# Turning the second feed-forward's down product: w_out stationary, 512 tokens moving, two sets of accumulator banks

## The chip, the cores and the metric

The kernel runs on one core of a Trainium2 chip. The metric is the device time of one execution in microseconds (us), less is better. The time before is the median of three runs; the profile is one more execution, taken by the hardware profiler. In the profile PE is TensorE (PEld its weight loads), DVE is VectorE, ACT is ScalarE, POOL is GpSimd and SP is SyncE, whose queue issues the output DMAs.

## What is computed

Three stages follow one another. An attention-like recurrence with decay runs over four sequences of 768 positions, eight heads of 48. Its output x (3072 tokens x 384) goes through a first feed-forward, `((x @ w1) * (x @ w2)) @ w3 @ w_out`. The second feed-forward is the stage that the change touches:

```python
def _moe2_ref(x, w_in, w_out):          # x 3072 x 384, w_in 384 x 2048, w_out 2048 x 384
    h = x @ w_in
    relu6 = np.clip(h + 3.0, 0.0, 6.0)
    g = h * relu6 / 6.0
    return (g @ w_out).astype(np.float32)
```

Every fp32 operand of the feed-forwards is split in a high and a low part of type fp32r, and a product is the sum of three matmuls: high by high, one operand's high by the other's low, and the reverse.

## The kernel before, in words

A tile is 512 tokens (`TOK`): 128 positions of each of the four sequences. There are six tiles (`STEPS`), 0 to 5 (`LAST`). The attention rounds and most of the first feed-forward are interleaved on TensorE up to about 411 us; then the last tile of the first feed-forward runs alone (L674 up, L687 down), and from about 467 us on the second feed-forward runs alone to the end.

**The second feed-forward.** For each tile there are sixteen chunks of 128 hidden units (`KF2`, index f). `up(s, t, f)` (L861 to L875, matmuls on L873) makes h for one chunk, with hidden units on partitions and the 512 tokens as columns: nine matmuls of 512 moving columns (three chunks of the 384 dims by three parts) into bank `hb[f % 2]`. ScalarE and VectorE then make g: ACT `gt = relu(h + 3)` (L980), DVE `graw = min(gt, 6) * h` (L1073), ACT `gh = high part` (L984), DVE `gl = graw - gh` (L1075). gh and gl have two buffers (f % 2), graw and gt one. `down(s, f)` (L877 to L898, matmuls on L893) adds this chunk's contribution to the output: for each of the four groups of 128 tokens (b), gh or gl of these tokens is the stationary operand (128 x 128) and 384 columns of w_out (woh, wol) move, three parts each. That is twelve matmuls of 384 columns a chunk, into four accumulators `oacc` of 128 tokens x 384 dims: `HB[0]`, `HB[1]`, `PT` and `bank[0]`. One step on TensorE is `up(f)` followed by `down(f - 1)`, by `two_tiles` (L900): the down of the last chunk of a tile stands behind the first up of the next tile. There are 96 downs. The last one (`halves`) waits for g in two halves of 256 tokens, so that its first two token groups can start early.

**Order and waits.** Each engine runs its own program and waits on semaphores. TensorE waits ahead of a down for `dve_gl` and `act_gh` of that chunk; ahead of the first down of a tile it waits until the four accumulators of the tile before were evicted (`act_o`, `dve_o`), and ahead of the very first until ScalarE has copied the first feed-forward's last result out of the banks (`act_y2`, L736). `outs` on ScalarE (L999) evicts the accumulators of b = 0, 1, 2 into `osb` when `pe_o` says that each is complete, VectorE's `outs` (L1092) evicts b = 3. SyncE (L842 to L845) sends each `osb[:, b, :]` (192 KB, 128 rows of 1,536 bytes) to `out` when it is there. `osb` has one buffer: the next tile's evictions wait for `out_done`.

The second feed-forward's very first group, `up(0, 0, 0)`, runs among the last downs of the first feed-forward (L911, L912).

Of the kernel before, what the change touches and what calls it, by code (L numbers as in the profile page):

```python
# [6 lines left out]
FP32 = mybir.dt.float32  # L7
FP32R = mybir.dt.float32r
U8 = mybir.dt.uint8
ALU = mybir.AluOpType  # L10
ACT = mybir.ActivationFunctionType

P = 128
B, H, S, D = 4, 8, 768, 48
T = P
STEPS = S // T
# [90 lines left out]
def program(nc, rkT, wT, rk, vp, u, w12, w3T, wo, w_in, w_out2, out):  # L107
# [81 lines left out]
    zl = [room(f"zl{t}", [P, KD, TOK], FP32R, z_at[t] + size_z) for t in range(2)]  # L189
    osb = room("osb", [P, B, DM], FP32, wf_at + 2 * size_z)  # L190
    g_at = x_at[LAST % 2]
# [3 lines left out]
    gl = room("gl", [P, 2, TOK], FP32R, g_at + 4 * TOK * 4)  # L195
    assert wf_at + 2 * size_z + B * DM * 4 <= y2_at
    assert g_at + 6 * TOK * 4 <= x_at[0]
# [5 lines left out]
    pa, pb = bank[KD], bank[KD + 1]  # L203
    oacc = [HB[:, 0, :], HB[:, 1, :], PT[:, :], bank[0][:, :]]
    hb = [pa, pb]
# [44 lines left out]
    def is_int(x):  # L250
        return isinstance(x, int)
# [553 lines left out]
    def _(sync):  # L805
# [36 lines left out]
        with sync.Fori(0, STEPS) as i:  # L842
            for b in range(B):
                sync.wait_ge(*((act_o, (B - 1) * i + b + 1) if b < B - 1 else (dve_o, i + 1)))
                sync.dma_start(out[bass.ds(i * T + b * S, T), :], osb[:, b, :]).then_inc(out_done, 16)  # L845
        sync.wait_ge(out_done, 16 * B * STEPS)


    @block.tensor
    def _(pe):  # L850
# [25 lines left out]

        def down(s, f):  # L877

            if is_int(s) and s == 0 and f % 2 == 0:
                pe.wait_ge(dve_wo, f // 2 + 1)  # L880
            if f == 0 and is_int(s) and s == 0:
                pe.wait_ge(act_y2, KD * STEPS)
            elif f == 0:
                pe.wait_ge(act_o, (B - 1) * s)
                pe.wait_ge(dve_o, s)
            for b in range(B):
                halves = is_int(s) and s == LAST and f == KF2 - 1
                if b == 0 or halves and b == B // 2:
                    pe.wait_ge(dve_gl, KF2 * s + f + 1 + (b > 0))
                    pe.wait_ge(act_gh, KF2 * s + f + 1 + (b > 0))  # L890
                cols = slice(b * T, (b + 1) * T)
                for part in range(3):
                    last = nc.tensor.matmul(oacc[b][:, 0:DM], (gh, gl, gh)[part][:, f % 2, cols],  # L893
                                            (woh, woh, wol)[part][:, f, :], start=(f == 0 and part == 0),
                                            stop=(f == KF2 - 1 and part == 2))
                if f == KF2 - 1 and b < B - 1:
                    last.then_inc(pe_o, 1)
            last.then_inc(pe_g, 1)  # L898

        def two_tiles(s, first):  # L900
            for t in range(2):
                for f in range(KF2):
                    if not (first and t == 0 and f == 0):
                        up(s + t, t, f)
                    if f:
                        down(s + t, f - 1)
                    elif not (first and t == 0):
                        down(s + t - 1, KF2 - 1)

# [4 lines left out]
        with pe.Fori(1, STEPS // 2) as i:  # L914
            two_tiles(2 * i, False)
        down(LAST, KF2 - 1)


    @block.scalar
    def _(act):  # L920
# [77 lines left out]

        def outs(s):  # L999

            if not (is_int(s) and s == 0):
                act.wait_ge(out_done, 16 * B * s)
            for b in range(B - 1):
                act.wait_ge(pe_o, (B - 1) * s + b + 1)
                nc.scalar.activation(osb[:, b, :], oacc[b][:, 0:DM], ACT.Copy, scale=1.0 / 6.0).then_inc(act_o, 1)

        def two_tiles(s, first, last):
            for t in range(2):
                for f in range(KF2):
                    (f2_halves if last and t == 1 and f == KF2 - 1 else f2)(s + t, f)  # L1010
                    if f == 0 and first and t == 0:
                        act_y2_out(act, LAST)
                    elif f == 0:
                        outs(s + t - 1)
                    if first and t == 0 and f < KF2 // 2 - 2:
                        wo_hi(f + 2)
                    if 4 <= f < 4 + KD and not (last and t == 1):
                        z_hi(s + t + 1, 1 - t, f - 4)
# [4 lines left out]
        two_tiles(STEPS - 2, False, True)  # L1023
        outs(LAST)


    @block.vector
    def _(dve):
# [62 lines left out]

        def outs(s):  # L1092

            if not (is_int(s) and s == 0):
                dve.wait_ge(out_done, 16 * B * s)
            dve.wait_ge(pe_g, KF2 * (s + 1))
            nc.vector.tensor_scalar(osb[:, B - 1, :], oacc[B - 1][:, 0:DM], 1.0 / 6.0, None,
                                    ALU.mult).then_inc(dve_o, 1)

        def two_tiles(s, first, last):  # L1100
            for t in range(2):
                for f in range(KF2):
                    (f2_halves if last and t == 1 and f == KF2 - 1 else f2)(s + t, f)
                    if f == 0 and not (first and t == 0):
                        outs(s + t - 1)
                    if first and t == 0 and f < KF2 // 2 - 2:
# [7 lines left out]
        two_tiles(STEPS - 2, False, True)  # L1114
        outs(LAST)

# [92 lines left out]
```

## Time and profile before

| | |
|---|---|
| runs | 871.54, 872.44, 873.52 us |
| median | 872.44 us |
| the profiled execution's own time | 873.13 us |
| its span, first to last instruction | 871.0 us |
| TensorE busy | 840.4 us (96%), weight loads 704.9 us |
| VectorE, ScalarE, GpSimd busy | 499.1, 339.7, 110.3 us |
| granted TensorE clock, mean | 0.998 |

A timeline row has the start in us from the span's start, the duration in us, the engine, the line, the operation and its tiles (out <- in), and in brackets the idle time ahead of it with what ended that. Matmuls are pipelined: one starts while the row of the one before still lasts, so "busy 100%" doesn't say how fast they follow each other. That is read from the distance between two starts. A short delay between matmuls doesn't appear as idle time either.

### The profile page before, as it was taken

The numbers are of one execution on the slowest core, as the hardware profiler recorded it, in microseconds if no ns is written. First come the engines' busy times: TensorE is split into PE (matmuls) and PEld (weight loads), VectorE is DVE, ScalarE is ACT, GpSimd is POOL, SyncE is SP. The second block draws the span as 40 slices with busy tenths as digits, with TensorE's granted clock in tenths as the row PEclk, the third lists the DMA queues.
The fourth block names the chain that finished last, engine by engine and source line by source line (L and its number), as shares of the span: only waits on it lengthen the run. The fifth ranks groups of instructions, "written<-read, shape, count | busy, mean of one in ns | idle before, by whom it ended". The sixth has DMA issues, their size and how long they took to land.

```text
span 871.0 us, 19382 instructions
## 1 busy us (share of the span) xinstructions
PE 840.4 (96%) x8368; PEld 704.9 (81%) x8368; DVE 499.1 (57%) x651; ACT 339.7 (39%) x664; POOL 110.3 (13%) x86
## 2 busy tenths in 40 slices
PE   3989989999999999999999999999999999999998
PEld 1556777787787787787888999999999999999997
DVE  5899888797797797782354533333433433333332
ACT  2344463552552552552344423323323333323322
POOL 1102313323323322421000000000000000000000
PEclk9999999999999999999999999999999999999999
DMA  8754134143143142104002001001001001000001
GB/s 337 282 153 117 33 86 102 39 95 83 47 106 80 39 117 69 50 26 162 22 1 108 1 1 37 2 1 37 1 1 37 1 1 37 0 0 30 7 0 36
DMA packets 12846, 51.81 MB, mean 59 GB/s; under 512 B 1792, under 2 KB 4992, under 8 KB 11040
## 3 DMA queue, kind: packets, MB, share of 16 engines
q1 hardware_dynamic: 12336, 48.63, 19.1%
q10 hardware_dynamic: 432, 2.03, 0.6%
q8 instruction: 61, 1.00, 0.5%
q14 instruction: 17, 0.14, 0.1%
HBM read 45.94 MB, written 4.72 MB: 58 GB/s over the span
## 4 chain that ended last, share of the span: by engine, by line
PE 75%; DVE 20%; issue 3%; ACT 1%; DMA 1%; DVEq 0%; ACTq 0%
PE bank L873 23%; PE bank L674 15%; PE HB L893 12%; DVE X L479 9%; PE bank L893 6%; PE PT L893 6%; PE bank L687 5%; DVE XR L562 2%; PE HB L316 2%; DVE T L483 2%; PE HB L297 1%; DVE XR L608 1%; DVE ab L714 1%; DVE xl L503 1%; PE bank L761 1%
## 5 line engine op out<-in xcount | busy, mean ns | idle before, releaser
L1073 DVE SCALAR_TENSOR_TENSOR graw<-gt,bank 128x512 f32<-128x512 f32 x95 | 65.3, 688 | 179.9 <-ACT gt L980 179.9
L980 ACT ACTIVATE gt<-bank 128x512 f32<-128x512 f32 x95 | 56.7, 597 | 188.4 <-PE bank L873 188.4
L674 PE MATMUL bank<-xh,w12h 128*128 128x512 f32 x288 | 115.0, 399 | 0.1
L674 PE MATMUL bank<-xh,w12l 128*128 128x512 f32 x288 | 114.9, 399 | 0.0
L873 PE MATMUL bank<-zh,wil 128*128 128x512 f32 x288 | 114.0, 396 | 0.0
L674 PE MATMUL bank<-xl,w12h 128*128 128x512 f32 x288 | 113.8, 395 | 0.0
L873 PE MATMUL bank<-zl,wih 128*128 128x512 f32 x288 | 113.7, 395 | 0.0
L873 PE MATMUL bank<-zh,wih 128*128 128x512 f32 x288 | 111.9, 389 | 0.0
L1075 DVE TENSOR_TENSOR gl<-graw,gh 128x512 fp32r<-128x512 f32 x95 | 65.8, 692 | 66.3 <-ACT gh L984 66.3
L984 ACT ACTIVATE gh<-graw 128x512 fp32r<-128x512 f32 x95 | 60.1, 632 | 72.0 <-DVE graw L1073 72.0
L479 DVE TENSOR_TENSOR X<-X,T 128x1024 f32<-128x1024 f32 x60 | 83.2, 1386 | 2.5
L725 POOL TENSOR_TENSOR abl<-ab,abh 128x512 fp32r<-128x512 f32 x40 | 56.7, 1419 | 216.3 <-ACT abh L720 216.3
L893 PE MATMUL HB<-woh,gh 128*128 128x384 f32 x192 | 65.3, 340 | 0.2 <-DVE gl L1089 0.2
L893 PE MATMUL HB<-wol,gh 128*128 128x384 f32 x192 | 65.4, 341 | 0.0
L893 PE MATMUL HB<-woh,gl 128*128 128x384 f32 x192 | 64.8, 338 | 0.0
L714 DVE TENSOR_TENSOR ab<-bank,a_sb 128x512 f32<-128x512 f32 x48 | 33.0, 687 | 54.9 <-PE bank L674 54.9
L674 PEld LDWEIGHTS bank<-xh,w12h 128*128 128x128 f32 x288 | 54.1, 188 | 12.0 <-issue 0.3
L674 PEld LDWEIGHTS bank<-xh,w12l 128*128 128x128 f32 x288 | 54.1, 188 | 11.8
L674 PEld LDWEIGHTS bank<-xl,w12h 128*128 128x128 f32 x288 | 54.1, 188 | 11.4
L873 PEld LDWEIGHTS bank<-zh,wil 128*128 128x128 f32 x288 | 54.0, 187 | 11.5
L761 PE MATMUL bank<-wo_sb,w 128*128 128x384 f32 x128 | 48.4, 527 | 13.6 <-DMA wo_sb<-in_wo 13.6
L873 PEld LDWEIGHTS bank<-zl,wih 128*128 128x128 f32 x288 | 54.0, 188 | 9.1
(122 smaller groups left out, 1536.5 us busy)
## 6 DMA issues: line engine op xcount, KB each, us to landing
nrk<-in_rk SPq DMA_DIRECT2D x11, 768.0 KB, 7.2
X<-in_rkT SPq DMA_DIRECT2D x20, 384.0 KB, 6.6
nv<-in_vp SPq DMA_DIRECT2D x12, 512.0 KB, 4.0
out_y<-osb SPq DMA_DIRECT2D x24, 192.0 KB, 1.9
W<-in_wT SPq DMA_DIRECT2D x22, 192.0 KB, 3.2
w<-in_w3T SPq DMA_DIRECT2D x8, 512.0 KB, 7.8
w12raw<-in_w SPq DMA_DIRECT2D x3, 1024.0 KB, 11.8
wiraw<-in_w_in SPq DMA_DIRECT2D x1, 3072.0 KB, 9.9
```

Of the source, the lines that this page charges most:

```text
L479: return nc.vector.tensor_tensor(here, here, products(size), ALU.mult)
L674: last = nc.tensor.matmul((pa if kind == "a" else pb)[:, :], lhs, (xh, xl, xh)[part][par][:, kk, :], start=(i == 0), stop=(i == UP // 2 - 1))
L687: last = nc.tensor.matmul(acc[n3][:, :], lhs, (abh, abl, abh)[part][:, at, :], start=(f == 0 and part == 0), stop=(f == KF - 1 and part == 2))
L714: nc.vector.tensor_tensor(ab[:], pb[:, :], a_sb[:], ALU.mult).then_inc(dve_ab, 1)
L725: nc.gpsimd.tensor_tensor(abl[:, at, :], ab[:], abh[:, at, :].bitcast(FP32), ALU.subtract).then_inc(pool_lo, 1)
L761: last = nc.tensor.matmul(acc[it % KD][:, 0:DM], w3[it][:, jt, :], wo_sb[:, jt, :], start=(jt == 0), stop=(jt == KF - 1))
L873: last = nc.tensor.matmul(hb[f % 2][:, :], (wih, wih, wil)[part][:, kk, f * P:(f + 1) * P], (zh, zl, zh)[part][t][:, kk, :], start=(i == 0 ...
L893: last = nc.tensor.matmul(oacc[b][:, 0:DM], (gh, gl, gh)[part][:, f % 2, cols], (woh, woh, wol)[part][:, f, :], start=(f == 0 and part == ...
L980: nc.scalar.activation(gt[:], hb[f % 2][:, :], ACT.Relu, bias=3.0).then_inc(act_t, 1)
L984: nc.scalar.activation(gh[:, f % 2, :], graw[:], ACT.Copy).then_inc(act_gh, 1)
L1073: nc.vector.scalar_tensor_tensor(graw[:], gt[:], 6.0, hb[f % 2][:, :], ALU.min, ALU.mult).then_inc(dve_g, 1)
L1075: nc.vector.tensor_tensor(gl[:, f % 2, :], graw[:], gh[:, f % 2, :].bitcast(FP32), ALU.subtract).then_inc(dve_gl, 1)
```

## The change

The down product is turned round. In `down(s, t, f)` a 128 x 128 block of w_out (128 hidden units by 128 output dims, n3 = 0, 1, 2) is stationary, and gh or gl of all 512 tokens moves: three blocks by three parts, nine matmuls of 512 columns in place of twelve of 384. The accumulators are three of 128 dims x 512 tokens, so `osb` and the output in memory have dims on partitions; the host turns the output back after the launch. The accumulators have two sets: HB[0], HB[1], PT for even tiles (t = 0), bank[0], bank[1], bank[2] for odd ones (t = 1). So the first down of a tile waits for the evictions of two tiles ago; the wait for `act_y2` moves from tile 0 to tile 1. ScalarE evicts two accumulators of 512 columns, VectorE the third. The last down is done in two halves of 256 tokens: nine matmuls of 256 columns for the first half, then nine for the second, and an accumulator is complete only in the second. SyncE sends three DMAs of 256 KB a tile (128 rows of 2,048 bytes) in place of four of 192 KB.

```diff
--- before.py
+++ after.py
@@ -187,13 +187,13 @@
     z_at = (x_at[0], wf_at)
     zh = [room(f"zh{t}", [P, KD, TOK], FP32R, z_at[t]) for t in range(2)]
     zl = [room(f"zl{t}", [P, KD, TOK], FP32R, z_at[t] + size_z) for t in range(2)]
-    osb = room("osb", [P, B, DM], FP32, wf_at + 2 * size_z)
+    osb = room("osb", [P, KD, TOK], FP32, wf_at + 2 * size_z)
     g_at = x_at[LAST % 2]
     gt = room("gt", [P, TOK], FP32, g_at)
     graw = room("graw", [P, TOK], FP32, g_at + TOK * 4)
     gh = room("gh", [P, 2, TOK], FP32R, g_at + 2 * TOK * 4)
     gl = room("gl", [P, 2, TOK], FP32R, g_at + 4 * TOK * 4)
-    assert wf_at + 2 * size_z + B * DM * 4 <= y2_at
+    assert wf_at + 2 * size_z + KD * TOK * 4 <= y2_at
     assert g_at + 6 * TOK * 4 <= x_at[0]
 
     bank = [nc.alloc_psum_tensor(f"bank{i}", [P, 512], FP32) for i in range(KD + 2)]
@@ -201,7 +201,8 @@
     PT = nc.alloc_psum_tensor("PT", [P, 512], FP32)
     acc = bank[0:KD]
     pa, pb = bank[KD], bank[KD + 1]
-    oacc = [HB[:, 0, :], HB[:, 1, :], PT[:, :], bank[0][:, :]]
+
+    oacc = [[HB[:, 0, :], HB[:, 1, :], PT[:, :]], [x[:, :] for x in acc]]
     hb = [pa, pb]
 
     def sem(name):
@@ -840,10 +841,10 @@
         for q in range(1, 4):
             sync.dma_start(woraw[:, 4 * q:4 * q + 4, :], w_out2[:, 4 * q:4 * q + 4, :]).then_inc(wo2_in[q], 16)
         with sync.Fori(0, STEPS) as i:
-            for b in range(B):
-                sync.wait_ge(*((act_o, (B - 1) * i + b + 1) if b < B - 1 else (dve_o, i + 1)))
-                sync.dma_start(out[bass.ds(i * T + b * S, T), :], osb[:, b, :]).then_inc(out_done, 16)
-        sync.wait_ge(out_done, 16 * B * STEPS)
+            for n3 in range(KD):
+                sync.wait_ge(*((act_o, (KD - 1) * i + n3 + 1) if n3 < KD - 1 else (dve_o, i + 1)))
+                sync.dma_start(out[bass.ds(i * KD + n3, 1)].rearrange("a p t -> (a p) t"), osb[:, n3, :]).then_inc(out_done, 16)
+        sync.wait_ge(out_done, 16 * KD * STEPS)
 
 
     @block.tensor
@@ -874,27 +875,29 @@
                                         (zh, zl, zh)[part][t][:, kk, :], start=(i == 0), stop=(i == 3 * KD - 1))
             last.then_inc(pe_h, 1)
 
-        def down(s, f):
+
+        def down(s, t, f):
 
             if is_int(s) and s == 0 and f % 2 == 0:
                 pe.wait_ge(dve_wo, f // 2 + 1)
-            if f == 0 and is_int(s) and s == 0:
+            if f == 0 and is_int(s) and s == 1:
                 pe.wait_ge(act_y2, KD * STEPS)
-            elif f == 0:
-                pe.wait_ge(act_o, (B - 1) * s)
-                pe.wait_ge(dve_o, s)
-            for b in range(B):
-                halves = is_int(s) and s == LAST and f == KF2 - 1
-                if b == 0 or halves and b == B // 2:
-                    pe.wait_ge(dve_gl, KF2 * s + f + 1 + (b > 0))
-                    pe.wait_ge(act_gh, KF2 * s + f + 1 + (b > 0))
-                cols = slice(b * T, (b + 1) * T)
-                for part in range(3):
-                    last = nc.tensor.matmul(oacc[b][:, 0:DM], (gh, gl, gh)[part][:, f % 2, cols],
-                                            (woh, woh, wol)[part][:, f, :], start=(f == 0 and part == 0),
-                                            stop=(f == KF2 - 1 and part == 2))
-                if f == KF2 - 1 and b < B - 1:
-                    last.then_inc(pe_o, 1)
+            elif f == 0 and not is_int(s):
+                pe.wait_ge(act_o, (KD - 1) * (s - 1))
+                pe.wait_ge(dve_o, s - 1)
+            halves = 2 if is_int(s) and s == LAST and f == KF2 - 1 else 1
+            for half in range(halves):
+                pe.wait_ge(dve_gl, KF2 * s + f + 1 + half)
+                pe.wait_ge(act_gh, KF2 * s + f + 1 + half)
+                cols = slice(half * TOK // halves, (half + 1) * TOK // halves)
+                for n3 in range(KD):
+                    dims = slice(n3 * P, (n3 + 1) * P)
+                    for part in range(3):
+                        last = nc.tensor.matmul(oacc[t][n3][:, cols], (woh, woh, wol)[part][:, f, dims],
+                                                (gh, gl, gh)[part][:, f % 2, cols], start=(f == 0 and part == 0),
+                                                stop=(f == KF2 - 1 and part == 2 and half == halves - 1))
+                    if f == KF2 - 1 and half == halves - 1 and n3 < KD - 1:
+                        last.then_inc(pe_o, 1)
             last.then_inc(pe_g, 1)
 
         def two_tiles(s, first):
@@ -903,9 +906,9 @@
                     if not (first and t == 0 and f == 0):
                         up(s + t, t, f)
                     if f:
-                        down(s + t, f - 1)
+                        down(s + t, t, f - 1)
                     elif not (first and t == 0):
-                        down(s + t - 1, KF2 - 1)
+                        down(s + t - 1, 1 - t, KF2 - 1)
 
 
         up(0, 0, 0)
@@ -913,7 +916,7 @@
         two_tiles(0, True)
         with pe.Fori(1, STEPS // 2) as i:
             two_tiles(2 * i, False)
-        down(LAST, KF2 - 1)
+        down(LAST, 1, KF2 - 1)
 
 
     @block.scalar
@@ -996,13 +999,13 @@
                 act.wait_ge(dve_g, KF2 * s + f + 1 + half)
                 nc.scalar.activation(gh[:, f % 2, cols], graw[:, cols], ACT.Copy).then_inc(act_gh, 1)
 
-        def outs(s):
+        def outs(s, t):
 
             if not (is_int(s) and s == 0):
-                act.wait_ge(out_done, 16 * B * s)
-            for b in range(B - 1):
-                act.wait_ge(pe_o, (B - 1) * s + b + 1)
-                nc.scalar.activation(osb[:, b, :], oacc[b][:, 0:DM], ACT.Copy, scale=1.0 / 6.0).then_inc(act_o, 1)
+                act.wait_ge(out_done, 16 * KD * s)
+            for n3 in range(KD - 1):
+                act.wait_ge(pe_o, (KD - 1) * s + n3 + 1)
+                nc.scalar.activation(osb[:, n3, :], oacc[t][n3], ACT.Copy, scale=1.0 / 6.0).then_inc(act_o, 1)
 
         def two_tiles(s, first, last):
             for t in range(2):
@@ -1011,7 +1014,7 @@
                     if f == 0 and first and t == 0:
                         act_y2_out(act, LAST)
                     elif f == 0:
-                        outs(s + t - 1)
+                        outs(s + t - 1, 1 - t)
                     if first and t == 0 and f < KF2 // 2 - 2:
                         wo_hi(f + 2)
                     if 4 <= f < 4 + KD and not (last and t == 1):
@@ -1021,7 +1024,7 @@
         with act.Fori(1, STEPS // 2 - 1) as i:
             two_tiles(2 * i, False, False)
         two_tiles(STEPS - 2, False, True)
-        outs(LAST)
+        outs(LAST, 1)
 
 
     @block.vector
@@ -1089,20 +1092,19 @@
                 nc.vector.tensor_tensor(gl[:, f % 2, cols], graw[:, cols], gh[:, f % 2, cols].bitcast(FP32),
                                         ALU.subtract).then_inc(dve_gl, 1)
 
-        def outs(s):
+        def outs(s, t):
 
             if not (is_int(s) and s == 0):
-                dve.wait_ge(out_done, 16 * B * s)
+                dve.wait_ge(out_done, 16 * KD * s)
             dve.wait_ge(pe_g, KF2 * (s + 1))
-            nc.vector.tensor_scalar(osb[:, B - 1, :], oacc[B - 1][:, 0:DM], 1.0 / 6.0, None,
-                                    ALU.mult).then_inc(dve_o, 1)
+            nc.vector.tensor_scalar(osb[:, KD - 1, :], oacc[t][KD - 1], 1.0 / 6.0, None, ALU.mult).then_inc(dve_o, 1)
 
         def two_tiles(s, first, last):
             for t in range(2):
                 for f in range(KF2):
                     (f2_halves if last and t == 1 and f == KF2 - 1 else f2)(s + t, f)
                     if f == 0 and not (first and t == 0):
-                        outs(s + t - 1)
+                        outs(s + t - 1, 1 - t)
                     if first and t == 0 and f < KF2 // 2 - 2:
                         wo_lo(f + 2)
                     if 4 <= f < 4 + KD and not (last and t == 1):
@@ -1112,7 +1114,7 @@
         with dve.Fori(1, STEPS // 2 - 1) as i:
             two_tiles(2 * i, False, False)
         two_tiles(STEPS - 2, False, True)
-        outs(LAST)
+        outs(LAST, 1)
 
 
     @block.gpsimd
@@ -1202,7 +1204,9 @@
         a = np.ascontiguousarray(laid[name])
         arrays["in_" + name] = a
         args.append(nc.dram_tensor("in_" + name, a.shape, mybir.dt.from_np(a.dtype), kind="ExternalInput").ap())
-    out = nc.dram_tensor("out_y", (NTOK, DM), FP32, kind="ExternalOutput").ap()
+    out = nc.dram_tensor("out_y", (STEPS * KD, P, TOK), FP32, kind="ExternalOutput").ap()
     program(nc, *args, out)
     result = run_bass_kernel_spmd(nc, [arrays], core_ids=[0])
-    return result.results[0]["out_y"]
+
+    turned_out = result.results[0]["out_y"].reshape(STEPS, KD, P, B, T)
+    return np.ascontiguousarray(turned_out.transpose(3, 0, 4, 1, 2)).reshape(NTOK, DM)
```

## Rows read from the trace of the kernel before

**Rows 1.** The page: busy PE, and TensorE's granted clock, in 40 slices of the span.

```profile
PE   3989989999999999999999999999999999999998
...
PEclk9999999999999999999999999999999999999999
```

**Rows 2.** Windows: stretch, length, then busy us (instructions) of PE, PEld, DVE, ACT, POOL; clock; DMA.

```profile
471.54:862.98 391.44, 391.44 (x1964) 354.52 (x1963) 145.18 (x212) 132.11 (x222) 0.00 (x0) 1.00 0.03 11
862.98:871.00 8.02, 4.62 (x25) 3.98 (x23) 2.07 (x5) 2.83 (x7) 0.00 (x0) 0.99 0.27 98
```

**Rows 3.** Timeline of PE, one step: down from 641.08, up from 643.19.

```profile
641.08 0.33 PE L893 MATMUL HB<-woh,gh 128*128 128x384 f32 x1
...
642.15 0.33 PE L893 MATMUL PT<-woh,gh 128*128 128x384 f32 x1
...
643.19 0.39 PE L873 MATMUL bank<-zh,wih 128*128 128x512 f32 x1
...
643.42 0.40 PE L873 MATMUL bank<-zl,wih 128*128 128x512 f32 x1
...
643.89 0.39 PE L873 MATMUL bank<-zh,wih 128*128 128x512 f32 x1
...
645.27 0.33 PE L893 MATMUL HB<-woh,gh 128*128 128x384 f32 x1
```

**Rows 4.** Timeline of PE: first matmul of an up, 92 steps apart.

```profile
475.72 0.39 PE L873 MATMUL bank<-zh,wih 128*128 128x512 f32 x1
...
860.90 0.39 PE L873 MATMUL bank<-zh,wih 128*128 128x512 f32 x1
```

**Rows 5.** Timeline of PE: 512-column matmuls in four unbroken groups of nine, first and next group's first.

```profile
459.24 0.39 PE L687 MATMUL bank<-abh,wfh 128*128 128x512 f32 x1
...
467.40 0.39 PE L873 MATMUL bank<-zh,wih 128*128 128x512 f32 x1
```

**Rows 6.** Timeline of PE: 512-column matmuls, second, seventh and fourteenth after a stop.

```profile
388.35 0.39 PE L674 MATMUL bank<-xl,w12h 128*128 128x512 f32 x1
...
389.50 0.39 PE L674 MATMUL bank<-xh,w12h 128*128 128x512 f32 x1
...
391.09 0.39 PE L674 MATMUL bank<-xl,w12h 128*128 128x512 f32 x1
```

**Rows 7.** Timeline: first and last link of the chain that makes g, same step.

```profile
641.28 0.60 ACT L980 ACTIVATE gt<-bank 128x512 f32<-128x512 f32 x1 [2.20 <-PE bank L873]
...
643.30 0.69 DVE L1075 TENSOR_TENSOR gl<-graw,gh 128x512 fp32r<-128x512 f32 x1 [0.70 <-ACT gh L984]
```

**Rows 8.** Timeline: evictions at the end of tile 0.

```profile
534.32 0.85 ACT L1005 ACTIVATE osb<-HB 128x384 f32<-128x384 f32 x2
...
535.05 0.55 DVE L1097 TENSOR_SCALAR osb<-bank 128x384 f32<-128x384 f32 x1
```

**Rows 9.** ScalarE's and VectorE's 128x512 instructions that read a bank (line L736; page, part 5).

```profile
L736 ACT ACTIVATE y<-bank x15: 592/597/606, 162.8 to 425.7; 128x512 f32<-128x512 f32 x15
...
L1073 DVE SCALAR_TENSOR_TENSOR graw<-gt,bank 128x512 f32<-128x512 f32 x95 | 65.3, 688 | 179.9 <-ACT gt L980 179.9
```

**Rows 10.** Timeline: the last down and the end.

```profile
865.41 0.44 PE L893 MATMUL HB<-woh,gh 128*128 128x384 f32 x1 [0.17 <-DVE gl L1089]
...
865.69 0.34 PE L893 MATMUL HB<-woh,gl 128*128 128x384 f32 x1
...
866.30 0.95 ACT L1005 ACTIVATE osb<-HB 128x384 f32<-128x384 f32 x2 [1.09 <-PE HB L893]
...
866.97 2.10 SPq L845 DMA_DIRECT2D out_y<-osb  x4
...
867.88 0.56 DVE L1097 TENSOR_SCALAR osb<-bank 128x384 f32<-128x384 f32 x1 [2.18 <-PE bank L893]
```

**Rows 11.** DMA view of 866 to 871 us: GB/s in 40 slices of 0.125 us.

```profile
GB/s 0 0 0 0 0 0 0 0 0 0 0 0 0 0 184 381 332 344 295 283 356 381 344 246 332 344 369 369 234 356 381 381 307 74 0 0 0 0 0 0
```

**Rows 12.** Timeline of PE: eight 128-column matmuls with weight loads of their own.

```profile
59.77 1.06 PE L305 MATMUL HB<-ident,X 128*128 128x128 f32 x8 [1.34 <-DVE AS L489]
```

## The prediction, made before the changed kernel was run

> **What bounds the kernel now.** I read the page first: TensorE is at 9 tenths in almost every slice, with the clock at 9 tenths or more throughout [rows 1]. Then the windows: in the second feed-forward, the only stage that the change touches, TensorE is busy 391.44 of 391.44 us, the clock is at its upper level (2.4 GHz, 1.00), VectorE has 145 us of work and ScalarE 132 [rows 2]. So this stage takes as long as its matmuls take to follow one another, and the question is the distance between two starts, since a busy share of 100% doesn't show it. The chain that makes g doesn't bound it: h of a chunk is complete shortly after 641.08, gt begins at 641.28 and gl ends at 643.30 + 0.69 = 643.99 [rows 7], and the down that needs it begins at 645.27 [rows 3], 1.28 us later. At the end of the kernel there is a short stretch of another kind, 8.02 us with TensorE busy for 4.62 of them [rows 2]: last chain, last down, evictions, output DMAs.
>
> **The cadence of a step.** From the first matmul of one up to that of 92 steps later it is 860.90 - 475.72 = 385.18 us, so a step of 21 matmuls takes 4.187 us [rows 4]. Every tile boundary in between is in it, and 92 times the single step read below gives the same, so no boundary costs anything. In that step the up takes 645.27 - 643.19 = 2.08 us for nine matmuls, 0.231 each [rows 3]; the down has the rest, 2.107 us for twelve. The last six of a down are 0.173 apart (642.15 to 643.19), the first six 0.178 (641.08 to 642.15) [rows 3]. At their best, 36 matmuls of 512 columns take 8.16 us, 0.2267 each [rows 5]. The difference between 0.2267 and 0.1733 is 0.0533 us for 128 columns, just 2.4 columns a ns; what is left of each is 0.0133 us that doesn't depend on the width. So a matmul costs its columns at the full clock and a fixed 13.3 ns, and on top the FF2 steps lose 2.08 - 2.04 = 0.040 us in each up and 2.107 - 2.080 = 0.027 in each down, which I call the excess. Something like it follows a stop of TensorE in the stage before: five gaps take 1.15 us there (0.230 each), the next seven 1.59 (0.227) [rows 6]. I don't know its cause.
>
> **The change part by part.**
>
> Columns: 12 x 384 = 4,608 before, 9 x 512 = 4,608 after. Nothing is gained there.
>
> Instructions: three matmuls and three weight loads fewer in each down. With the fixed cost of 13.3 ns that is 0.040 us a down: 2.080 becomes 2.040. The excess is the unknown. The nearest row is the excess of the same product's first six matmuls, which I keep: a new down takes 2.040 + 0.027 = 2.067 us. The ends: all nine behave as in the up, whose form is the same (2.08, gain 0.027 a down), or none has an excess, as in rows 5 (2.040, gain 0.067). There are 96 downs, 95 of them whole: 95 x 0.040 = 3.8 us, with ends 95 x 0.027 = 2.6 and 95 x 0.067 = 6.4.
>
> Here a rule of the Trainium skill speaks against the change ("TensorE: Matmul & The Clock Gate", section "Back-to-back issue gap"): a matmul that follows another takes its columns at 2.4 GHz and only 2.5 ns more. By it three matmuls fewer would save 7.5 ns a down, an estimate of 0.7 us in all. The rows stand against it with 13.3 ns where every matmul has a weight load of its own.
>
> Two sets of banks: the first down of a tile no longer waits for the evictions of the tile before. They are over in time already: at the boundary ScalarE evicts two accumulators from 534.32 on, VectorE its own at 535.05 for 0.55 us [rows 8], and ScalarE's third (0.48) is done by about 535.7, while the next down comes one up (2.08) and a bit after 534.3, at about 536.4. Worth nothing. The same holds for the wait for the first feed-forward's copies, which moves to tile 1: TensorE goes from the up that begins at 467.40 [rows 5] into tile 0's first down without a stop.
>
> Evictions in the middle: ScalarE makes two of 512 columns (0.60 each [rows 9]) instead of three of 384 (0.48 each), VectorE one of 0.69 [rows 9] instead of 0.55. ScalarE ends 0.2 us earlier, VectorE 0.14 later, and both have until the next gt and graw, more than 1 us after. Cost nothing; if the 1.28 us of slack were gone, each would count five times, once a boundary. SP sends 15 DMAs instead of 20 for tiles 0 to 4, with the same bytes and a tile's time (67 us) for them.
>
> The end: this is where the change costs. Before, token group 0 is complete after three matmuls of the last down: first start 865.41, second 865.69 [rows 10], ScalarE begins at 866.30, SP issues the first output DMA at 866.97. After, an accumulator is complete only when its second half is: the first one with the twelfth matmul of 256 columns. No row has that width. Its gap is bounded by 0.12 (106.7 ns of columns and the fixed cost) and 0.173 (384 columns); eight matmuls of 128 columns take 1.06 us [rows 12], some 0.11 to 0.12 each, so the weight load, not the columns, sets that gap, and half way from there to 0.173 is 0.14, which I take. The twelfth starts at 865.69 + 10 x 0.14 = 867.09; its result reaches ScalarE after 0.38 (before it was 0.43, for a longer matmul), the eviction takes 0.60, the DMA's issue 0.20: 868.27, or 1.3 us later than 866.97. Behind that, the last tile's 0.786 MB leave in one unbroken stream from 867.75 to 870.25 [rows 11], 0.8 us behind the first issue; so the DMA engines set the end, and the later first issue moves all of it. The third accumulator is ready in time for that (18th matmul at 867.9, VectorE until about 869.0, data from 870.0 on for 0.8 us, against a stream until 871.5). The end costs 1.3 us; with 0.173 it is 1.6, and with 0.12 and a stream at the slices' best rate (0.786 MB at 381 GB/s, 2.06 us in place of 2.4) it is 0.75.
>
> **The sum.** -3.8 + 1.3 = -2.5 us. The profiled execution took 873.13 (span 871.0 and 2.1 around it), which is 0.69 above the median of 872.44; the difference goes on the median: 869.9 us. A measurement of this kernel tells some 0.2% from no change, 1.74 us: below 870.70 is faster, above 874.18 slower.
>
> **The rivals.** (a) The excess fills the down as it fills the up. For it: nine matmuls of 512 columns in FF2 have always taken 2.08 us. Against it: the down's last six never had it. 2.6 - 1.3 = 1.3 us faster, 871.1: no change by the bound. (b) The excess goes from the down, as the same form runs in the first feed-forward's last tile [rows 5]. Against it: the up of the same steps has it. 6.4 - 1.3 = 5.1, 867.3. (c) The fixed cost isn't one of the instruction but grows with the columns (0.226 over 512 and 0.173 over 384 differ by only 2% a column), and only a sliver of it is saved: 95 x 0.0075 = 0.7 saved, 1.3 lost, 873.0. That is the skill's rule above in this kernel's terms; against it stand rows 3 and 5. (d) The slower side: each down matmul pays the worst gap of the up. Two gaps from 643.42 to 643.89 take 0.47 [rows 3], 0.235 each; the stationary blocks now come from the large w_out tiles and the moving columns from g, which VectorE has just written. 9 x 0.235 = 2.115, 0.008 more than 2.107: 95 x 0.008 = 0.8 lost and 1.3 at the end, 874.5. It decides as soon as the mean gap in a down is over 0.2325 (2.093 a down). Against it: the up's mean is 0.231 with the same kinds of tiles. That the change doesn't do what it says I see no way to: instruction counts fix it.
>
> **How the numbers follow.** Forecast 0.57, (a) 0.20, (b) 0.11, (c) 0.05, (d) 0.07. The forecast with its end's worst price (1.6) is still 2.2 faster. Faster: 0.57 + 0.11 = 0.68; same: 0.20 + 0.05 = 0.25; slower: 0.07. The range goes from (b)'s 867.3 to 872.2, which takes in (a) with the dear end (871.4) and some scatter of the runs (half a us either way); outside are (c), (d) and the half of (b) below its centre, 0.17 together.
>
> **What would show it.** The line of the down has 873 matmuls, 855 of them 128x512; the step, over 92 steps, is 4.147 us (a: 4.160; b: 4.120; c: 4.180; d: 4.195), with the up still 2.08 and, in a down, the last three gaps at 0.227 and the first six together some 0.03 longer than six times that. No idle TensorE at the boundaries; gl ready 1.2 us or more ahead of its down. At the end: 256-column matmuls 0.12 to 0.17 apart, first output DMA about 2.9 us after the first matmul of the last down (1.56 before), and a stream of 2.1 to 2.5 us behind it. The prediction is wrong if the up's cadence changes too, if a wait on `act_o` or `dve_o` shows, or if the end costs more than 2 us.

## The result: 9.3 us faster, most of it from a cost that the prediction kept

The changed kernel takes 864.11 us (median of 5 runs, 861.91 to 864.26), the kernel before 873.45 us in the same session (median of 5, 871.54 to 873.74). The ratio is 0.9894, 95% interval 0.9883 to 0.9905: 1.1% faster, 9.3 us, where 2.5 us were forecast and the range ended at 867.3. In a later session the same kernel came to 862.51 against 872.70, ratio 0.9888 (0.9870 to 0.9906).

The page of the kernel after, part 1 (busy us, share, instructions): 279 matmuls and as many weight loads fewer, and TensorE's busy share at 96% as before.

```profile
PE 828.9 (96%) x8089; PEld 664.9 (77%) x8089; DVE 499.9 (58%) x651; ACT 338.6 (39%) x658; POOL 110.3 (13%) x86
```

The timeline of TensorE after: the first matmul of an up 91 steps apart, and one step between.

```profile
477.69 0.39 PE L874 MATMUL bank<-zh,wih 128*128 128x512 f32 x1
...
640.89 0.39 PE L874 MATMUL bank<-zh,wih 128*128 128x512 f32 x1
...
642.93 0.39 PE L896 MATMUL HB<-gh,woh 128*128 128x512 f32 x1
...
644.97 0.39 PE L874 MATMUL bank<-zh,wih 128*128 128x512 f32 x1
...
848.97 0.39 PE L874 MATMUL bank<-zh,wih 128*128 128x512 f32 x1
```

From 477.69 to 848.97 it is 371.28 us for 91 steps, which is 4.080 a step, against 4.187 [rows 4]. The down takes 2.04 us instead of 2.107, and the up, which was not touched, takes 2.04 instead of 2.08 [rows 3]: all eighteen matmuls of a step start 0.2267 apart, as in [rows 5]. The page's group of the up's third part, before and after, shows it as well: its matmuls last 396 ns on average before and 389 after.

```profile
L873 PE MATMUL bank<-zh,wil 128*128 128x512 f32 x288 | 114.0, 396 | 0.0
...
L874 PE MATMUL bank<-zh,wil 128*128 128x512 f32 x288 | 112.0, 389 | 0.0
```

The end of the kernel after, in the timeline:

```profile
853.44 0.38 PE L896 MATMUL bank<-gh,woh 128*128 128x256 f32 x1 [0.23 <-DVE gl L1092]
...
853.66 0.28 PE L896 MATMUL bank<-gl,woh 128*128 128x256 f32 x1
...
854.85 0.28 PE L896 MATMUL bank<-gh,wol 128*128 128x256 f32 x1
...
855.23 1.09 ACT L1008 ACTIVATE osb<-bank 128x512 f32<-128x512 f32 x2 [1.99 <-PE bank L896]
...
855.57 0.28 PE L896 MATMUL bank<-gh,wol 128*128 128x256 f32 x1
855.95 0.69 DVE L1100 TENSOR_SCALAR osb<-bank 128x512 f32<-128x512 f32 x1 [2.23 <-PE bank L896]
856.00 1.51 SPq L846 DMA_DIRECT2D out_y<-osb  x3
```

And the DMA view of 855 to 860 us, GB/s in 40 slices of 0.125 us, which answers to [rows 11]:

```profile
GB/s 0 0 0 0 0 0 0 0 0 0 0 0 0 0 115 311 442 344 393 360 426 344 410 344 442 361 328 442 344 426 360 99 0 0 0 0 0 0 0 0
```

The 256-column matmuls are 0.12 apart (854.85 is the twelfth, ten gaps behind 853.66). The first output DMA is issued 2.56 us after the first matmul of the last down, 1.56 before [rows 10], and the stream behind it takes 18 slices instead of 20, at up to 442 GB/s. From that first matmul to the end of the span it is 6.35 us, 5.59 before: the end costs 0.76 us.

The account of the two profiled executions: the span fell by 11.2 us (871.0 to 859.8). From the up at 467.40 [rows 5] (465.45 after) to the first matmul of the last down it is 398.01 us before and 387.99 after, 10.0 less; the end takes 0.76 more; the other 1.95 lie ahead of the stage, which the change doesn't touch. In the eleven experiments this up starts anywhere between 464.9 and 467.8 us, so that part is scatter, and it is why the medians, not the two profiles, give the gain.

### The profile page after: what moved, and what is told of

It is laid out like the page before. It is cut to its first block, busy times and chain, and to the rows that moved or that the text cites. A ratio compares the mean times of both kernels' runs of the same rounds, so it can differ in the third digit from the quotient of the medians.

```text
span 859.8 us, 18794 instructions
## 1 busy us (share of the span) xinstructions
PE 828.9 (96%) x8089; PEld 664.9 (77%) x8089; DVE 499.9 (58%) x651; ACT 338.6 (39%) x658; POOL 110.3 (13%) x86
## 4 chain that ended last, share of the span: by engine, by line
PE 75%; DVE 20%; issue 3%; ACT 1%; DMA 1%; DVEq 0%; ACTq 0%
PE bank L874 23%; PE bank L675 15%; PE bank L896 11%; DVE X L480 9%; PE HB L896 8%; PE bank L688 5%; PE PT L896 4%; DVE XR L563 2%; PE HB L298 2%; PE HB L317 2%; DVE T L484 2%; DVE XR L609 1%; DVE ab L715 1%; DVE xl L504 1%; PE PT L351 1%
## 5 line engine op out<-in xcount | busy, mean ns | idle before, releaser
L874 PE MATMUL bank<-zh,wil 128*128 128x512 f32 x288 | 112.0, 389 | 0.0
L874 PEld LDWEIGHTS bank<-zh,wil 128*128 128x128 f32 x288 | 54.0, 188 | 11.2
L874 PEld LDWEIGHTS bank<-zh,wih 128*128 128x128 f32 x288 | 54.0, 188 | 11.2
L404 ACT ACTIVATE XR<-X 128x1024 f32<-128x1024 f32 x24 | 25.5, 1061 | 87.9 <-DVE X L480 87.9
L896 PE MATMUL bank<-gh,woh 128*128 128x512 f32 (+1 forms) x147 | 56.6, 385 | 0.2 <-DVE gl L1092 0.2
```

Source lines behind the costliest of these rows:

```text
L874: last = nc.tensor.matmul(hb[f % 2][:, :], (wih, wih, wil)[part][:, kk, f * P:(f + 1) * P], (zh, zl, zh)[part][t][:, kk, :], start=(i == 0 ...
L896: last = nc.tensor.matmul(oacc[t][n3][:, cols], (woh, woh, wol)[part][:, f, dims], (gh, gl, gh)[part][:, f % 2, cols], start=(f == 0 and p ...
```

## Experiments

Three theories for the excess, the 0.067 us a step that went with the change. **P, pace**: matmuls with a weight load each, one every 0.199 us on average, come faster than something can feed them; every 0.227 us they don't. **O, orientation**: the weight loads of before read g, which ScalarE and VectorE write meanwhile. Later, **M, mix**: matmuls lose time behind a change of width, from 384 to 512 columns or back. The step times below are those that repeat over the stage of each run's trace. A gap is the distance from one matmul's start to the next; gaps in ns are from the trace's starts, of which the rows show two decimals. A gap is called flat where it has no excess: 226.7 ns at 512 columns, 173.3 at 384. But for the two runs of the end, each experiment is a single execution, so its step says more than its time. The edits are shown shortened, some lines of them in words.

**Orientation against the rest.** The first run keeps twelve matmuls of 384 columns and swaps the operands; the second keeps nine of 512 and swaps them back.

```diff
 kernel before, first run:
-nc.tensor.matmul(oacc[b][:, 0:DM], (gh, gl, gh)[part][:, f % 2, cols], (woh, woh, wol)[part][:, f, :], ...
+nc.tensor.matmul(oacc[b][:, 0:DM], (woh, woh, wol)[part][:, f, b % KD * P:(b % KD + 1) * P], (gh, gl, gh)[part][:, f % 2, 0:DM], ...
 changed kernel, second run:
+wide = [w[:].rearrange("p k d -> p (k d)") for w in (woh, woh, wol)]; at = min(f, KF2 - 2) * DM
-nc.tensor.matmul(oacc[t][n3][:, cols], (woh, woh, wol)[part][:, f, dims], (gh, gl, gh)[part][:, f % 2, cols], ...
+nc.tensor.matmul(oacc[t][n3][:, cols], (gh, gl, gh)[part][:, f % 2, dims], wide[part][:, at + cols.start:at + cols.stop], ...
```

> From the kernel before, with the operands of each down matmul swapped but count and width kept: twelve matmuls of 384 columns, a block of w_out stationary, 384 of the 512 tokens moving (one token group in four is left out, the fourth accumulator repeats the first block of dims). Theory P (pace: the excess comes when matmuls and weight loads come as fast as 21 in 4.1 us, too fast for what feeds TensorE): the orientation means nothing, step 4.18 to 4.19 us, as before. Theory O (orientation: weight loads that read g, which ScalarE and VectorE write in the same step, cost the excess): step 4.120 us, ups 2.040, downs 2.080.

> From the changed kernel, with the operands swapped back but count and width kept: nine matmuls of 512 columns, g of a token group stationary, 512 columns of w_out (one chunk's 384 and 128 of the next) moving; the result is not the reference's product, and the fourth token group is left out. Theory P: step 4.080 us, no excess. Theory O: the excess is back, step 4.12 to 4.15 us, up at 2.08.

The timeline of TensorE, first run (w_out stationary, 384 columns), up from 642.38, down from 644.46:

```profile
642.38 0.39 PE L873 MATMUL bank<-zh,wih 128*128 128x512 f32 x1
...
644.46 0.33 PE L893 MATMUL HB<-gh,woh 128*128 128x384 f32 x1
...
646.56 0.39 PE L873 MATMUL bank<-zh,wih 128*128 128x512 f32 x1
```

Second run (g stationary, 512 columns), up from 641.31, down from 643.35:

```profile
641.31 0.39 PE L874 MATMUL bank<-zh,wih 128*128 128x512 f32 x1
...
643.35 0.39 PE L898 MATMUL HB<-woh,gh 128*128 128x512 f32 x1
...
645.39 0.39 PE L874 MATMUL bank<-zh,wih 128*128 128x512 f32 x1
```

The first has the step of the kernel before, 4.187 us, with its gaps to within a ns; the second the step of the kernel after, 4.080. They took 872.65 and 862.64 us, with 874.27 for the kernel before beside them. So turning the product round is worth nothing by itself; the widths and counts that come with it are all. Theory O fell.

**Waits.** From the kernel before, static blocks take the place of g as stationary operand, once with the waits for g and once without.

```diff
-(gh, gl, gh)[part][:, f % 2, cols]
+(wih, wil, wih)[part][:, 0, cols]
 only in the run without waits:
-if b == 0 or halves and b == B // 2:
-    pe.wait_ge(dve_gl, KF2 * s + f + 1 + (b > 0))
-    pe.wait_ge(act_gh, KF2 * s + f + 1 + (b > 0))
```

> From the kernel before, the down reads blocks of the first weights (written long ago) in place of gh and gl, and its waits for gh and gl are gone; twelve of 384 columns stay. The output leaves g out. Theory P: if the feed is held up by the wait, which lets TensorE's queue run short, the excess goes or shrinks (4.120 to 4.15 us a step); if it is the mere rate of instructions, it stays at 4.187. Theory O: 4.120 us.

> As the run without waits, but the waits for gh and gl stay. The output leaves g out. Theory P: 4.187 us, as before. Theory O: 4.120 us, since no weight load reads g.

The timeline of the run without waits, one step:

```profile
643.54 0.39 PE L873 MATMUL bank<-zh,wih 128*128 128x512 f32 x1
...
645.62 0.33 PE L890 MATMUL HB<-woh,wih 128*128 128x384 f32 x1
...
647.73 0.39 PE L873 MATMUL bank<-zh,wih 128*128 128x512 f32 x1
```

Both runs have 4.187 us a step and the same gaps (873.01 and 872.91 us). Neither the wait for g ahead of the down nor what fills the stationary operand has a part in the excess. (How far TensorE's program runs ahead once the wait is gone, no row shows.) What stayed was the mere rate, or the mix of widths.

**Rate against mix.** One run makes everything faster and uniform: the up moves 384 tokens too. The other has the rate of the changed kernel, nearly, and a mix: one block of dims of three moves 384 tokens.

```diff
 kernel before, first run:
-nc.tensor.matmul(hb[f % 2][:, :], ..., (zh, zl, zh)[part][t][:, kk, :], ...
+nc.tensor.matmul(hb[f % 2][:, 0:DM], ..., (zh, zl, zh)[part][t][:, kk, 0:DM], ...
 changed kernel, second run:
+cols = slice(half * TOK // halves, min((half + 1) * TOK // halves, TOK if n3 else DM))
```

> From the kernel before: the up moves 384 of the 512 tokens too (the last 128 tokens of h are left out), so that all 21 matmuls of a step have 384 columns and come faster than in any run so far. Theory P (pace: matmuls and loads come faster than something can feed them; 0.199 us each is too fast, 0.227 isn't): the excess stays or grows, step over 3.70 us. Theory M (mix: a change of width between consecutive matmuls costs the excess over the next six to nine of them): no excess, 21 x 0.1733 = 3.640 us.

> From the changed kernel: the first of the three blocks of dims moves 384 columns instead of 512 (the last 128 tokens of 128 dims are left out): 15 matmuls of 512 and 3 of 384, two changes of width a step, at a mean pace of 0.218 us. Flat it would be 15 x 0.2267 + 3 x 0.1733 = 3.920 us. Theory M: 3.95 to 4.00, with the gaps after each change of width as in the kernel before (229, 233, 236 ... after 384 to 512). Theory P: 3.920, or at most a third of the excess of before (0.02).

All at 384, the timeline from the middle of a down (643.95, its fifth matmul) over the next up:

```profile
643.95 0.33 PE L893 MATMUL HB<-woh,gl 128*128 128x384 f32 x1
...
645.34 0.33 PE L873 MATMUL bank<-zh,wih 128*128 128x384 f32 x1
...
646.90 0.33 PE L893 MATMUL HB<-woh,gh 128*128 128x384 f32 x1
```

Eight gaps in 1.39 us and nine in 1.56, 0.173 each: away from the tile boundaries a step is 3.640 us, flat (the mean over the stage is 3.648: at four of the five tile boundaries two gaps are some 0.26 and 0.25 us; VectorE's eviction ends 0.35 us ahead of the first of them, so that the shorter steps leave the evictions too little time there is likely, and not shown). The kernel took 821.17 us. The pace was higher than ever and the excess was gone: theory P fell. The mixed run, a step from one down to the next:

```profile
641.19 0.33 PE L897 MATMUL HB<-gh,woh 128*128 128x384 f32 x1
...
641.71 0.40 PE L897 MATMUL HB<-gh,woh 128*128 128x512 f32 x1
...
643.10 0.39 PE L874 MATMUL bank<-zh,wih 128*128 128x512 f32 x1
...
645.15 0.33 PE L897 MATMUL HB<-gh,woh 128*128 128x384 f32 x1
```

Its step is 3.960 us, 0.040 over flat (3.920), and the loss sits where the width went from 384 to 512: six matmuls from 641.71 take 1.39 instead of 1.36, while the up's nine take 2.044 (2.08 in the kernel before), only the first gap, 0.231, being longer than flat. The three narrow ones lose 3 ns together. The gaps aren't the forecast ones: 241, 224, 231, 236, 228, 233 ns in place of 229, 233, 236 and so on. Three matmuls of another width among eighteen are enough to bring a loss back. Theory M holds in place, sign and sum.

**The number of changes of width.** The same matmuls as in the run without waits, with half and with three times the changes.

```diff
 two ups, then two downs:
-for f in range(KF2):  up(f); down(f - 1)
+for f in range(0, KF2, 2):  up(f); up(f + 1); down(f - 1); down(f)
 three of the up, four of the down, in turns:
+turns(up(f), down(f - 1))      # up yields after every 3 matmuls, down after every 4
```

> From the run with static blocks in place of gh and gl and no wait for them: two ups, then two downs, so the same matmuls with half as many changes of width. Theory M: the excess falls to half or so, 4.153 us a step (range 4.145 to 4.165), and the later matmuls of each group of 18 or 24 are flat at 226.7 and 173.3 ns. Theory P: 4.187, unchanged.

> From the run with static blocks in place of gh and gl and no wait for them: the nine matmuls of the up and the twelve of the down take turns, three of 512 columns and four of 384, so the same matmuls with six changes of width a step instead of two. Theory M (each change of width costs over the matmuls behind it): the excess grows with the changes but each group is too short to pay all of it; by the first gaps seen after a change (171, 175, 178, 185 and 229, 233, 236 ns) a group of four costs 16 ns and one of three 18 ns more than flat, 3 x 34 = 0.10 us a step against 0.067 before: 4.22 us (4.20 to 4.26). If a change costs its whole 27 or 40 ns however short the group, 4.32. Rival (the excess belongs to something else that comes once a step, such as the semaphore signals or the switch of tiles): 4.187, unchanged.

Two and two: down from 641.82, second down from 643.93, up from 646.01, second up from 648.09, down again at 650.13.

```profile
641.82 0.33 PE L890 MATMUL HB<-woh,wih 128*128 128x384 f32 x1
...
643.93 0.33 PE L890 MATMUL HB<-woh,wih 128*128 128x384 f32 x1
...
646.01 0.39 PE L873 MATMUL bank<-zh,wih 128*128 128x512 f32 x1
...
648.09 0.39 PE L873 MATMUL bank<-zh,wih 128*128 128x512 f32 x1
...
650.13 0.33 PE L890 MATMUL HB<-woh,wih 128*128 128x384 f32 x1
```

The first down of a pair takes 2.11 us, the second 2.08; the first up 2.08, the second 2.04. A pair of steps takes 8.307 us, 4.153 each, to the ns what half the excess gives. This is the clearest reading of the cause: the first group after a change of width pays, the second doesn't. (The run's time, 872.93 us, hides it: here a tile's first down follows the last down of the tile before at once and waits for its evictions, 4.0 us in five boundaries.)

In turns of three and four, the timeline:

```profile
639.99 0.40 PE L873 MATMUL bank<-zh,wih 128*128 128x512 f32 x1
...
640.69 0.33 PE L892 MATMUL HB<-woh,wih 128*128 128x384 f32 x1
...
641.40 0.40 PE L873 MATMUL bank<-zh,wih 128*128 128x512 f32 x1
...
644.23 0.40 PE L873 MATMUL bank<-zh,wih 128*128 128x512 f32 x1
```

The step is 4.24 us (639.99 to 644.23), so the excess is 0.120 where it was 0.067: the step is in the range given (4.20 to 4.26) and far from the 4.32 that whole prices of 27 and 40 ns a change would give. Four narrow ones after a change lose 13 ns (168, 178, 185, 176), three wide ones 27 (237, 233, 236). The run's 896.74 us are mostly of other making: TensorE stopped at five tile boundaries for evictions (9.7 us in all, 1.9 each) and once for the first feed-forward's copies (1.1), and behind each boundary's stop the clock was at its lower level for a while, as in the windows view (columns as in [rows 2]; the 0.50 is the clock, 1.2 GHz):

```profile
538.50:541.00 2.50, 2.50 (x9) 2.22 (x8) 0.00 (x0) 0.00 (x0) 0.00 (x0) 0.50 0.68 242
```

In the same stretch of the timeline three gaps of 512 columns take 1.28 us and four of 384 take 1.28:

```profile
539.02 0.63 PE L873 MATMUL bank<-zh,wih 128*128 128x512 f32 x1
...
540.30 0.53 PE L892 MATMUL HB<-woh,wil 128*128 128x384 f32 x1
...
541.58 0.44 PE L873 MATMUL bank<-zh,wih 128*128 128x512 f32 x1
```

That is 427 and 320 ns, just their columns at 1.2 GHz. At the lower level neither the fixed 13.3 ns nor the loss behind a change of width shows, so both are prices of the upper one.

**One set of banks.** The changed kernel with the wait of the kernel before.

```diff
-oacc = [[HB[:, 0, :], HB[:, 1, :], PT[:, :]], [x[:, :] for x in acc]]
+oacc = [[HB[:, 0, :], HB[:, 1, :], PT[:, :]]] * 2
-if f == 0 and is_int(s) and s == 1:
-    pe.wait_ge(act_y2, KD * STEPS)
-elif f == 0 and not is_int(s):
-    pe.wait_ge(act_o, (KD - 1) * (s - 1))
-    pe.wait_ge(dve_o, s - 1)
+if f == 0 and not (is_int(s) and s == 0):
+    pe.wait_ge(act_o, (KD - 1) * s)
+    pe.wait_ge(dve_o, s)
```

> The changed kernel with one set of accumulators (HB[0], HB[1], PT) for all tiles and the wait for the evictions of the tile just before, as in the kernel before. All theories: step 4.080 us, no stop at a tile boundary, no difference in time beyond the scatter (861.9 to 864.3 so far). If the two sets are worth something, each of five boundaries is longer than 4.080.

The first tile boundary in its timeline:

```profile
531.91 0.39 PE L874 MATMUL bank<-zh,wih 128*128 128x512 f32 x1
531.96 1.07 ACT L1006 ACTIVATE osb<-HB 128x512 f32<-128x512 f32 x2
...
532.70 0.68 DVE L1098 TENSOR_SCALAR osb<-PT 128x512 f32<-128x512 f32 x1
...
533.95 0.39 PE L894 MATMUL HB<-gh,woh 128*128 128x512 f32 x1
```

The evictions end by 533.38, 0.57 us ahead of the down that waits for them. The gaps run on at 226 and 227 ns across this boundary and three others; at the one near 729.6 us three gaps are 237, 233 and 230 ns, 0.02 us in all, with the evictions as early as here. The kernel took 863.09 us, inside the scatter of the changed one. The second set is worth nothing that these numbers can show.

**The end.** The changed kernel again, and a version whose last down finishes the first block of dims before it starts the others.

```diff
-for half in range(halves):
-    wait for half; for n3 in range(KD): three matmuls of 256 columns
+for n3 in range(KD):
+    n3 == 0: for each half: wait for it, three matmuls of 256 columns
+    n3 > 0: three matmuls of 512 columns
```

> The changed kernel as it is, once more, beside the next run. All theories: 861.9 to 864.3 us, step 4.080; first matmul of the last down to the end of the span 6.3 to 6.4 us, of which 2.56 us to the first output DMA's issue.

> The changed kernel with the last down in another order: the first block of dims in two halves of 256 tokens (six matmuls of 256 columns), then the second and third block with all 512 tokens (six of 512), so the first accumulator is complete after six matmuls in place of twelve. Theory: the stream of output DMAs begins with its first issue, so the end shortens by six gaps of 0.12 us, 0.7 us (0.4 to 0.8, if the second and third DMA come too late for an unbroken stream), the rest stays: 0.08% of the time, which the timing may not tell, but the end read from the profile does (5.6 to 6.0 us in place of 6.36). Rival: the end is set by the third accumulator, whose completion moves by less than 0.1 us: the end is unchanged.

The second version's end:

```profile
854.21 0.39 PE L898 MATMUL bank<-gh,woh 128*128 128x256 f32 x1 [0.23 <-DVE gl L1094]
...
855.03 0.40 PE L898 MATMUL bank<-gh,woh 128*128 128x512 f32 x1
...
855.29 1.23 ACT L1010 ACTIVATE osb<-bank 128x512 f32<-128x512 f32 x2 [1.29 <-PE bank L898]
...
856.07 1.82 SPq L846 DMA_DIRECT2D out_y<-osb  x3
...
856.69 0.69 DVE L1102 TENSOR_SCALAR osb<-bank 128x512 f32<-128x512 f32 x1 [2.20 <-PE bank L898]
```

Its DMA view of 855 to 860 us, GB/s in slices of 0.125 us:

```profile
GB/s 0 0 0 0 0 0 0 0 0 0 0 0 0 0 0 295 344 442 328 344 426 361 426 360 410 360 99 262 360 426 360 410 262 17 0 0 0 0 0 0
```

The first output DMA goes out 1.86 us after the first matmul, 0.70 earlier than in the changed kernel. From 854.21 to the end of the span (860.0) it is 5.8 us against 6.4 for the changed kernel in the same session, so in the changed kernel the stream's start sets the end: the third accumulator's eviction begins 2.48 us after the first matmul of the last down, no earlier to speak of than before (2.51). Of the 0.70 us at the start 0.56 reach the end, because the stream has a dip now (99 and 262 GB/s from 858.25 on). The third eviction ends at 857.38, and data come 0.8 us behind an issue, so by this estimate the third DMA's data begin just then. The times can't tell the two versions apart: 862.24 against 862.51 us (ratios to before 0.9877, interval 0.9860 to 0.9893, and 0.9888).

## Why the prediction was wrong, step by step

**What bounds the kernel** held: the stage is the distance between matmuls' starts, nothing waits, and the slack of the g chain didn't matter.

**The fixed cost** held. The term of 13.3 ns a matmul beside its columns, the same at each width, gave 3.8 us for 285 matmuls fewer in 95 downs. Three widths now show it: 226.7 ns at 512, 173.3 at 384 (all-384 run), 120 at 256 (last down), each its columns at 2.4 GHz and 13.3. So rival (c) is out. (The transposes of [rows 12], 128 columns wide, follow each other at 108 to 110 ns, where the sum would give 67; the price holds from 256 columns on, at the upper clock.) The Trainium skill's 2.5 ns over the columns ("TensorE: Matmul & The Clock Gate", "Back-to-back issue gap") are stated there for the isolated gap; the prediction set them against matmuls that each bring a weight load, and these show 13.3.

**The excess is the step that failed**: "The nearest row is the excess of the same product's first six matmuls, which I keep", and with it the up's 2.08, on which no part of the sum was put at all. Both went to zero. The two excesses, 0.027 in the down and 0.040 in the up, were read as properties of each group; they are the price of going from 512 to 384 columns and back, and the change removes both by making every matmul 512 wide. That is 0.067 a step, 6.3 us, the larger part of the gain, of which the forecast had nothing and rival (b) only the down's share (5.1 us in all). The prediction's own sign of being wrong, a change in the up's cadence, came true. [Rows 3] held the clue: the first six matmuls of a down slow and the last six at 0.173 is a settling after the change, and [rows 5] are four groups in a row of one width without any. [Rows 6] held the other, and the prediction named it without following it: slow gaps that go over into flat ones behind a break in the stream. The argument against (b), "the up of the same steps has it", took the up's excess for independent of the down's.

**The end** had the right mechanism and was dear: 1.3 us forecast, 0.76 measured. The gap of a 256-column matmul was put at 0.14 and is 0.12, so the first DMA went out 1.0 later instead of 1.3, and the stream of 2,048-byte rows is shorter by 0.25.

**The costs put at zero** (evictions in the middle, two sets of banks, fewer DMAs) were zero: the 91 steps at 4.080 us have five tile boundaries among them.

Sum with the measured terms: -3.8 - 6.3 + 0.8 = -9.3 us, and -9.3 is what the medians show.

## What to carry to other kernels

When two groups of matmuls alternate, read the gaps inside each group from start to start, position by position, and not only their mean: a group that starts slow and ends at its flat rate is paying for what came before it, and a change to the one group then moves the time of the other. Where a product can be laid out either way, count matmuls at a fixed price each (13.3 ns here, at the upper clock and from 256 columns on) and prefer the layout whose moving width equals its neighbour's; if widths must differ, make the groups long (two ups, then two downs halves the loss in the steady stage, if no wait comes of it), not interleaved. A double buffer is worth only the wait that shows in the timeline ahead of it, and here none did.

## What the runs showed of the hardware

A change between 512 and 384 moving columns costs TensorE time over the matmuls behind it, the same to within a ns in every step of the steady stage and in four kernels with other operands and waits: 512 to 384, gaps of 171, 175, 178, 185, 176, 181 ns and then 173; 384 to 512, gaps of 229, 233, 236, 224, 231, 236, 228, 233, 230 and then 227, so 27 and 40 ns in all. Some gaps are below flat, so it isn't a plain wait. Where a group is too short to settle, the next doesn't start from the beginning of its sequence: in the run with three narrow ones among eighteen, the wide ones begin at 241, 224, 231.

The settling isn't bound to a change of width. In the all-384 run the last down follows a down of its own width, but behind a wait for g:

```profile
813.49 0.44 PE L893 MATMUL HB<-woh,gh 128*128 128x384 f32 x1 [0.19 <-DVE gl L1089]
813.77 0.33 PE L893 MATMUL HB<-woh,gl 128*128 128x384 f32 x1
...
814.84 0.33 PE L893 MATMUL PT<-woh,gl 128*128 128x384 f32 x1
```

The first gap is 278 ns, and the six from 813.77 to 814.84 are 171, 175, 178, 185, 176, 181, the sequence above. Behind the same wait in the kernel before, [rows 10], it was 277 and then only 175, 175, 175, so a stop doesn't always bring it. In the second feed-forward of the kernel before there are no stops up to its last down, and the change of width is the break that brings it, twice a step. A change from 256 to 512, in the version with the last down by dims, brings it too: 233, 236, 229, 232, 231, 28 ns in five. Going from 512 to 256 in the changed kernel's last down showed no loss (117 to 121 ns, flat 120), but that is behind a wait, with 223 for the first gap.

What in TensorE makes the settling, and where in its sequence a group enters, stays open: weight source, orientation, waits and the pace at the upper clock were each varied and aren't it.
